# Rows folded before a sequence transform, and keys rounded without copies, in a chained attention and two-MLP kernel

## The edit

The rows of each batch are folded like the columns: row s and row 576 - s are added or subtracted, so that the transform over rows works on 289 rows in three tiles (64, 128, 97) instead of 576 in five. Rows 289 and up are stored in reverse inside their blocks of 64 (`token_order`; queries, mixing tables and the output are permuted on the host). The fold has three levels now: columns, then rows (against `fold_rev`, filled by five DMAs), then columns again. The high keys stand in both halves of `k_high` and the low keys replace them in the lower half of `k_low`, so the copies of keys are gone; queries are rounded before keys. `x_raw` is stored tile by tile, so that a batch moves to `x_flat` in two or three DMAs. The last pair's output transposes go behind the first L1132 products. The small tables are loaded before the last batch moves.

```diff
-        x_raw = sb("x_raw", [P, 2, PPB, NT, P], stack=weights_late)
-        fold_mid = sb("fold_mid", [P, PPB, 2, P], stack=weights_late)
+        x_raw = sb("x_raw", [P, 2, NT, PPB, P], stack=weights_late)
...
-        x_att = sb("x_att", [P, PAIRS, NT, P], stack=early)
+        x_att = sb("x_att", [P, PAIRS, FT, P], stack=early)
+        fold_mid = sb("fold_mid", [P, NT, PPB, P], stack=early)
+        fold_rev = sb("fold_rev", [P, FT, PPB, P], stack=early)
...
-            dve.wait_ge(rounded, 2 * (2 * p + h) + 1)
-            nc.vector.scalar_tensor_tensor(k_pair[0:HD, o, :], raw[0:HD, o, 0, :], SCALE,
-                                           k_pair[0:HD, o, :].bitcast(F32), ALU.mult, ALU.subtract
+            dve.wait_ge(rounded, 2 * (2 * p + h) + 2)
+            nc.vector.scalar_tensor_tensor(k_low[0:HD, o, :], raw[0:HD, o, 0, :], SCALE,
+                                           k_high[0:HD, o, :].bitcast(F32), ALU.mult, ALU.subtract
...
-                    sp.dma_start(k_mask[0:HD, o, :].bitcast(F32), k_pair[HD:P, o, :].bitcast(F32)
-                                 ).then_inc(high_copied[o], 16)
-                    sp.wait_ge(rounded, 2 * u + 2)
...
+                def reverse(b):
+                    if b == 0:
+                        sp.wait_ge(cleared, 1)
+                    sp.wait_ge(folded, FOLD_STEPS * b + FOLD_LEVEL)
+                    for dst, src in ((fold_rev[1:HD + 1, 0:2, :, :], fold_mid[0:HD, 3:5, :, :]),
+                                     (fold_rev[0:1, 0:2, :, :], fold_mid[P - 1:P, 3:5, :, :]),
+                                     (fold_rev[HD + 1:P, 1, :, :], fold_mid[HD:P - 1, 3, :, :]),
+                                     (fold_rev[HD + 1:fold_rows(2) - 1, 0, :, :], fold_mid[fold_rows(2):P, 2, :, :]),
+                                     (fold_rev[1:HD, 2, :, :], fold_mid[HD:P - 1, 4, :, :])):
+                        sp.dma_start(dst, src).then_inc(reversed_in, 16)
...
                 load_head(0)
                 load_head(1)
-                load_head(2)
-                load_values(0)
-                load_head(3)
-                load_values(1)
                 for u in range(UNITS):
                     copy_high(u)
+                    if u == 1:
+                        load_head(2)
+                        load_values(0)
+                        load_head(3)
+                        load_values(1)
...
-                    if b > 0 and n == 0:
+                    if b > 0 and n == 2:
                         flatten(b - 1)
+                    b, n = divmod(u - FOLD_FROM, 2 * PPB)
+                    if b >= 0 and n == 2:
+                        reverse(b)
...
                 flatten(B - 2)
-                flatten(B - 1)
                 for half in range(2):
                     after(sp, pv_done[half], PAIRS - 1)
-                for j in range(4):
-                    load_w2(j)
                 sp.dma_start(model[:, :, :], model_tab).then_inc(small_tables, 16)
                 sp.dma_start(nyquist[:, :], nyq_tab).then_inc(small_tables, 16)
                 sp.dma_start(batch_sel[:, :], sel_tab).then_inc(small_tables, 16)
+                flatten(B - 1)
+                reverse(B - 1)
+                for j in range(4):
+                    load_w2(j)
...
                     if n == 0:
                         pool.wait_ge(norm_done, PPB * (b + 1))
+                        nc.gpsimd.tensor_tensor(mid[:, 0:4:3, :, 0], x[:, 0:2, :, 0], x[:, 2:4, :, 0], ALU.add
+                                                ).then_inc(folded, 1)
+                        nc.gpsimd.tensor_tensor(mid[:, 1:3, :, 0], x[:, 0:2, :, 0], x[:, 2:4, :, 0], ALU.subtract
+                                                ).then_inc(folded, 1)
+                    if n < 3:
+                        tiles = (slice(3, 5), slice(1, 3), slice(0, 1))[n]
+                        low, high = x[:, 0:2, tiles, 1:P], x[:, 3:1:-1, tiles, P - 1:0:-1]
+                        nc.gpsimd.tensor_tensor(mid[:, 2:4, tiles, 1:P], low, high, ALU.subtract
+                                                ).then_inc(folded, 1)
+                        nc.gpsimd.tensor_tensor(mid[:, 0:2, tiles, 1:P], low, high, ALU.add).then_inc(folded, 1)
+                    elif n == 3:
+                        pool.wait_ge(reversed_in, 16 * REVERSE_DMAS * (b + 1))
+                        for a, c, op in ((0, 2, ALU.add), (2, 3, ALU.subtract), (3, 4, ALU.add)):
+                            nc.gpsimd.tensor_tensor(att[:, a:c, :, 0], lower[:, a:c, :, 0], upper[:, a:c, :, 0], op
+                                                    ).then_inc(folded, 1)
+                        nc.gpsimd.tensor_tensor(lower[:, 0:2, :, 1:P], lower[:, 0:2, :, 1:P], upper[:, 0:2, :, 1:P],
+                                                ALU.add).then_inc(folded, 1)
+                    elif n == 4:
+                        nc.gpsimd.tensor_tensor(lower[:, 2:4, :, 1:P], lower[:, 2:4, :, 1:P], upper[:, 2:4, :, 1:P],
+                                                ALU.subtract).then_inc(folded, 1)
+                        pool.wait_ge(folded, FOLD_STEPS * (b + 1) - 2)
                     else:
+                        low, high = lower[:, 0:4:2, :, 1:P], lower[:, 1:4:2, :, P - 1:0:-1]
+                        if n == 5:
+                            nc.gpsimd.tensor_tensor(att[:, 0:4:2, :, 1:P], low, high, ALU.add).then_inc(folded, 1)
+                        else:
+                            nc.gpsimd.tensor_tensor(att[:, 1:4:2, :, 1:P], low, high, ALU.subtract
+                                                    ).then_inc(folded, 1)
...
-                            nc.scalar.activation(y_even[:, m, S * b + HALF:S * b + S], src[:, HALF - 2:0:-1],
-                                                 ACT.Copy).then_inc(ev_even, 1)
+                            nc.scalar.activation(y_even[:, m, S * b + HALF:S * b + UPPER], src[:, S - UPPER + 1:HALF - 1],
+                                                 ACT.Copy)
+                            nc.scalar.activation(upper_blocks(y_even[:, m, S * b + UPPER:S * b + S]),
+                                                 upper_blocks(src[:, 1:S - UPPER + 1])[:, ::-1, :], ACT.Copy
+                                                 ).then_inc(ev_even, 1)
...
-                    pe.wait_ge(norm_done, PAIRS)
...
-                    for t in range(NT):
-                        rows = tile_rows(t)
+                    for t in range(FT):
+                        rows = fold_rows(t)
                         mm = nc.tensor.matmul(psum[6 + g][0:2, 0:HALF], mid[0:rows, 2 * g:2 * g + 2, 3, t, 0],
-                                              cos_seq[0:rows, t, :], start=t == 0, stop=t == NT - 1)
+                                              cos_seq[0:rows, t, :], start=t == 0, stop=t == FT - 1)
                     mm.then_inc(y_done, 1)
+                    if not g:
+                        pe_out_rows(pe, PAIRS - 1, free=())
```

More of the change, by code:

```diff
@@ L38 @@
 NT = 5
+FT = 3
 NEVEN = D // 4 + 1
@@ L68, in prob_start, with fold_rows, token_order @@
     return HD + sum(HD + P * n for n in range(1, t))
+def fold_rows(t):
+    return (HD, P, HALF - HD - P)[t]
+def token_order():
+    order = np.arange(S)
+    for c in range(4, S // HD):
+        a = max(HD * c, HALF)
+        order[a:HD * c + HD] = order[a:HD * c + HD][::-1].copy()
+    return order
 def transform_tables():
@@ L75, in transform_tables @@
     ang = 2 * np.pi * (np.outer(s, k) % S) / S
-    seq = np.zeros((2, P, NT, HALF), np.float32)
-    for t in range(NT):
-        rows, a = tile_rows(t), tile_start(t)
+    seq = np.zeros((2, P, FT, HALF), np.float32)
+    for t in range(FT):
+        rows, a = fold_rows(t), tile_start(t)
         seq[0, :rows, t] = np.cos(ang[a:a + rows])
@@ L121, in build @@
         operands.close()
-        cos_seq = sb("cos_seq", [P, NT, HALF], stack=early)
-        sin_seq = sb("sin_seq", [P, NT, HALF], stack=early)
+        cos_seq = sb("cos_seq", [P, FT, HALF], stack=early)
+        sin_seq = sb("sin_seq", [P, FT, HALF], stack=early)
         attention = ExitStack()
-        sb("raw_rest", [P, 2 * (SLOTS * S - NT * HALF)], stack=attention)
+        sb("raw_rest", [P, 2 * (SLOTS * S - FT * HALF)], stack=attention)
         q_pair = sb("q_pair", [P, SLOTS, S], F32R, stack=attention)
-        k_pair = sb("k_pair", [P, SLOTS, S], F32R, stack=attention)
+        k_high = sb("k_high", [P, SLOTS, S], F32R, stack=attention)
         q_mask = sb("q_mask", [P, SLOTS, S], F32R, stack=attention)
-        k_mask = sb("k_mask", [P, SLOTS, S], F32R, stack=attention)
+        k_low = sb("k_low", [P, SLOTS, S], F32R, stack=attention)
         v_sb = sb("v_sb", [P, 2, NT, P], stack=attention)
@@ L173, in build @@
         load_v = [sem(f"load_v{i}") for i in range(2)]
-        tables_in, mix_in, xf_in, stored = map(sem, ("tables_in", "mix_in", "xf_in", "stored"))
+        tables_in, mix_in, xf_in, reversed_in, stored = map(
```

(87 more changed lines are left out.)

9 lines of the change are left out of this document (3 added, 6 removed).

## What the kernel has to compute

```python
# B, H, S, D = 4, 8, 576, 64; d_model = 512, hidden 2048, all float32
scores = q @ k.T / sqrt(D), masked by blocks of 64 rows (block_i >= block_j)
attn = softmax(scores) @ v                     # heads side by side: x is [4, 576, 512]
u = x + real(fft(fft(x, axis=1), axis=2))      # first over the 576 rows, then over the 512 columns
y = u + relu(layernorm(u) @ w_ch1) @ w_ch2
z = y + (y.T @ U @ V).T                        # mixing over the rows, rank 32
out = z + relu(z @ moe2_w_ch1) @ moe2_w_ch2
```

## Where the time went without the edit

| | before |
|---|---|
| median of 3 runs | 1113.85 us |
| profiled execution: its time, its span | 1114.33 us, 1112.4 us |
| TensorE matmul busy | 1089.9 us (98%) |
| VectorE busy | 393.1 us (35%) |
| ScalarE busy | 489.9 us (44%) |
| GpSimd busy | 669.0 us (60%) |
| granted TensorE clock | full speed in all 40 slices |
| chain that ended last | TensorE 96%, DMA 2%, VectorE 1% |

### Its profile

One profiled execution on the slowest core, in us unless ns is written; L12 is line 12 of the kernel. 1 busy time (PEld: TensorE's weight loads), 2 busy tenths in 40 slices (PEclk: granted clock), 3 DMA queues, 4 the chain that ended last, 5 costly groups with the idle time before them and its releaser, 6 DMA issues.

```text
span 1112.4 us, 17722 instructions
## 1 busy us (share of the span) xinstructions
PE 1089.9 (98%) x6100; PEld 948.8 (85%) x6100; DVE 393.1 (35%) x778; ACT 489.9 (44%) x1078; POOL 669.0 (60%) x597
## 2 busy tenths in 40 slices
PE   4999999999999999999999999999999999999998
PEld 3888887668999999899998996899999999999897
DVE  5898995345323222232232114233112121121211
ACT  5777775123443444344433433344434434444432
POOL 6578985433666666566665662465655665566564
PEclk9999999999999999999999999999999999999999
DMA  9769876801000000000000431000000000000000
GB/s 268 206 206 233 224 181 158 275 17 48 1 1 1 1 1 1 1 0 0 0 0 0 133 126 45 1 1 29 1 1 29 1 29 0 0 28 0 29 1 29
DMA packets 34219, 64.01 MB, mean 58 GB/s; under 512 B 3494, under 2 KB 12712, under 8 KB 34152
## 3 DMA queue, kind: packets, MB, share of 16 engines
q1 hardware_dynamic: 34072, 62.84, 19.8%
q10 hardware_dynamic: 80, 0.29, 0.1%
HBM read 44.25 MB, written 4.72 MB: 44 GB/s over the span
## 4 chain that ended last, share of the span: by engine, by line
PE 96%; DMA 2%; DVE 1%; SPq 1%; issue 0%; POOL 0%; ACT 0%; DVEq 0%; POOLq 0%
PE banks_ps L501 36%; PE banks_ps L515 36%; PE banks_ps L269 5%; PE banks_ps L400 4%; PE banks_ps L1144 4%; PE banks_ps L349 3%; PE banks_ps L1163 2%; PE banks_ps L639 2%; PE banks_ps L530 1%; DMA q_mask<-q_pair 1%; PE banks_ps L343 1%; PE banks_ps L1166 1%; PE banks_ps L421 1%; SPq L699 1%; PE banks_ps L1132 0%; DMA raw<-kq 0%
## 5 line engine op out<-in xcount | busy, mean ns | idle before, releaser
L555 POOL TENSOR_TENSOR w_lo<-w_raw,w_hi 128x512 fp32r<-128x512 f32 x192 | 248.8, 1296 | 266.5 <-ACT w_hi L551 266.5
L586 DVE SCALAR_TENSOR_TENSOR h_lo<-banks_ps,h_hi 128x384 fp32r<-128x384 f32 x192 | 107.0, 557 | 545.3 <-ACT h_hi L582 545.3
L564 POOL TENSOR_TENSOR w_lo<-w_raw,w_hi 128x512 fp32r<-128x512 f32 x192 | 247.4, 1289 | 42.5 <-ACT w_hi L560 41.2
L501 PE MATMUL banks_ps<-inT_hi,w_hi 128*128 128x384 f32 x768 | 260.6, 339 | 0.0
L501 PE MATMUL banks_ps<-inT_hi,w_lo 128*128 128x384 f32 x768 | 258.7, 337 | 0.0
L501 PE MATMUL banks_ps<-inT_lo,w_hi 128*128 128x384 f32 x768 | 257.8, 336 | 0.0
L515 PE MATMUL banks_ps<-w_hi,h_lo 128*128 128x512 f32 x576 | 227.8, 396 | 0.0
L515 PE MATMUL banks_ps<-w_lo,h_hi 128*128 128x512 f32 x576 | 227.4, 395 | 0.0
L515 PE MATMUL banks_ps<-w_hi,h_hi 128*128 128x512 f32 x576 | 224.9, 390 | 0.0
L582 ACT ACTIVATE h_hi<-banks_ps 128x384 fp32r<-128x384 f32 x192 | 94.5, 492 | 265.2 <-PE banks_ps L501 265.2
L560 ACT ACTIVATE w_hi<-w_raw 128x512 fp32r<-128x512 f32 x192 | 121.0, 630 | 155.5 <-PE banks_ps L515 155.5
(11 more groups left out here) (98 smaller groups left out, 1104.4 us busy)
## 6 DMA issues: line engine op xcount, KB each, us to landing
raw<-kq SPq DMA_DIRECT2D x32, 576.0 KB, 5.5
v_sb<-v_tiles SPq DMA_DIRECT2D x16, 320.0 KB, 5.8
k_mask<-k_pair SPq DMA_DIRECT2D x32, 144.0 KB, 4.3
q_mask<-q_pair SPq DMA_DIRECT2D x32, 144.0 KB, 5.0
w_raw<-w1a SPq DMA_DIRECT2D x16, 256.0 KB, 5.6
w_raw<-w2a SPq DMA_DIRECT2D x16, 256.0 KB, 5.7
w_raw<-w1b SPq DMA_DIRECT2D x16, 256.0 KB, 2.6
w_raw<-w2b SPq DMA_DIRECT2D x16, 256.0 KB, 2.9
```

Source lines behind the costliest of these rows:

```text
L501: m = nc.tensor.matmul(hid_ps[r][:, 0:CN], a[:, r, kd, :], b[:, parity, kd, :], start=kd == 0 and b is inT_hi and a is w1_hi, stop=kd == K ...
L555: nc.gpsimd.tensor_tensor(w1_lo[:, slab % 2, :, :], w1_raw[:, slab, :, :], w1_hi[:, slab % 2, :, :].bitcast(F32), ALU.subtract).then_inc(w ...
L564: nc.gpsimd.tensor_tensor(w2_lo[:, slab % 2, :], w2_raw[:, slab, :], w2_hi[:, slab % 2, :].bitcast(F32), ALU.subtract).then_inc(w2_lo_done, 1)
L586: nc.vector.scalar_tensor_tensor(h_lo[:, slab % 2, :], hid_ps[slab % 2][:, 0:CN], 0.0, h_hi[:, slab % 2, :].bitcast(F32), ALU.max, ALU.sub ...
```

## On the chip

New time over old: 1.0236, so slower.

The changed kernel takes 1140.88 us, the median of 4 runs (1139.52 to 1141.78), against 1114.06 us for the kernel before on the same chip. The ratio is 1.0236 (95% interval 1.0218 to 1.0255): slower by about 27 us, where 20 us less were forecast.

The account below looks back on a forecast made before the run. The prediction took TensorE to set the time where the change acts. It summed 20.2 + 3 + 1.5 - 4 - 1, about 20 us less, to 1093.5 us, with a range of 1088 to 1100 us.

Parts of the forecast that it names:

- the stall of TensorE behind GpSimd in the second transform: Second transform: TensorE runs four of nine tiles ahead, to about 210 us, then waits for GpSimd's additions; 4 us lost.
- The strongest way to end slower: GpSimd behind in every batch: 7 us lost in each of three and at the end, about 1118 us; slower: chance 0.03.
- GpSimd free near 213 us: Last batch's fold: GpSimd finishes near 213 us, while its second-transform additions fall due near 206 us.
- The first level: Last batch's fold on GpSimd: the first of three levels takes about 7.5 us.
- the passes of 762 columns: Fold on GpSimd: a pass of 762 columns put at 1.85 us, from 1.26 us for 508.
- 20.2 us from three tiles instead of five, at an unchanged price per product: First transform, main term: each half gives back 9.05 + 1.07 us on TensorE, 20.2 us for both.
- 3 us from the start: Before the first product: queries rounded first, no key copies, fewer loads queued; 3 us gained.
- 1 us lost in attention: Attention stage: GpSimd has more work and waits for the row reversal; 1 us lost.
- 1.5 us from the output transposes behind the first products: Last pair's output transposes behind the Nyquist products hide the 1.14 us wait for normalized rows; 1.5 us gained.
- the forecast's terms without the stall: Gains of 20.2, 3 and 1.5 us less 1 us in attention, leaving out the 4 us stall.

Follow-up runs that it names:

- attention eased: Changed kernel with folds behind the row reversal one head later and last pair's values loaded before the tables: 1133.14 us; with nine odd-part buffers too, 1095.78 us.

## Afterwards

### Why the prediction was wrong

**The main cause.** In the transform over columns (the second transform) of the first two batches, TensorE waited 5.77 us for GpSimd, its granted clock fell from 1.00 to 0.50 (1.2 of 2.4 GHz), and it stayed there for some 73 us, from 222 us to about 296 us, while TensorE was busy throughout. With nine buffers instead of two for the results that GpSimd still has to add, so that the wait does not arise, the changed kernel took 1102.25 instead of 1140.88 us: 38.6 us, of which 5.8 are the wait and some 33 the half clock. The trace gives the same by parts: five tiles of the second transform took 14.0 us where they take 7.5 at full clock (6.5 lost), the other half's first transform 30.9 instead of 16.5 (14.4 lost), its second transform 27.2 instead of 14.8 (12.3 lost), and 0.7 at the MLP's start, 33.9 in all.

The Trainium skill, "TensorE: Matmul & The Clock Gate", Part 1: The HAM clock gate, says that TensorE's clock drops to half when it has been idle. The trace agrees: 0.50 behind the 5.77 us of waiting, 1.00 without it. The same section says that sustained activity brings the full clock back. Here the measurement decides otherwise: TensorE was 100% busy from 236 to 294 us at 0.50. The section also puts the ramp back to the full clock at less than 1% of a typical kernel's span. Here the low clock cost some 33 of 1141 us, 2.9%.

**Why the clock stayed low.** The wait alone costs less: put into the kernel before by idle additions on GpSimd, where the first transform still has five tiles, 5.35 us of waiting cost 13.8 us in all (1128.15 against 1114.36), because the clock was back within the first products of the next first transform. The changed kernel with four buffers kept the low clock in three of four executions (1134.8 to 1137.95 us), in the profiled one behind a wait of only 3.12 us; the fourth took 1107.31 us at a mean granted clock of 0.994, so it is not certain each time. What differs is shown by taking the changed kernel's products over all 128 rows of each tile instead of 64, 128 and 97, the rest as it was: 1113.94 us instead of 1140.88, with the clock back at about 241 us, behind a wait that was even longer (9.0 us). Of these 26.9 us some 6 are the products' own price, 1.47 instead of 1.86 us per group of six at full clock. In the kernel before with the wait of 5.35 us, cutting the tiles to at most 96 rows put the return off from 2 to 16 us into the first transform.

So the partly filled tiles that folding leaves are what kept the clock low through the first transform of the other two batches. The second transform behind it, whose products are those of the kernel before, then ran all its 27.2 us at 0.50 as well; in an execution with attention eased the clock came back in the middle of it. How much is the rows as such and how much the pace of the products, which the full rows also quicken, was not separated: the cut in the kernel before left the pace at full clock unchanged (2.90 us per group of ten) and cost only some 7 us.

Point by point:

- *The step that failed:* the stall of TensorE behind GpSimd in the second transform, "then it stalls some 4 us". That GpSimd would be late, that two buffers let TensorE run four tiles ahead, and that it would then wait, was right; the wait was 5.77 us. But it was priced as idle time alone. At a granted clock of 0.50 the work behind it cost some 33 us more, a term that the forecast put at nothing, and the sign of the forecast hung on that. The strongest way to end slower was sought in GpSimd's load in attention instead, and was not it.
- *GpSimd free near 213 us:* it was 220.6 us. Its last fold began at 197.2 us, since attention ended later than forecast, and the reversed rows took 8.95 us of waiting instead of 5. The first level (6.6 us against 7.5) and the passes of 762 columns (1.80 us against 1.85) were near.
- *20.2 us from three tiles instead of five, at an unchanged price per product:* nearly right where the clock was full. With nine buffers, and with the folds taken later and the last pair's values loaded earlier in attention, each half took 1.65 + 14.83 us instead of 2.7 + 22.63, so 17.7 us for both. The price per record rose from 0.283 to 0.309 us (14.83 us by 48), which took 2.5 us.
- *3 us from the start:* TensorE did start 5.35 us earlier (9.22 against 14.57), but pair 0 then waited for other things, and the last value products of its iteration started at 26.38 instead of 27.80 us: 1.4 us were left.
- *1 us lost in attention:* too little. The last value products started at 189.19 instead of 185.26 us; 3.64 us of it was TensorE's wait for the last pair's values, whose load stood behind the row reversal and the tables in the queue. Behind that wait too the granted clock was 0.50, for 3.4 us, and the products took 4.34 instead of 2.95 us. Taking the folds behind the reversal one head later and loading these values before the tables gave 4.3 us back at full clock (1099.81 to 1095.51 us, profiled executions with nine buffers); the medians differ by 6.5 us, and by 7.7 us with two buffers, but the clock differs there too.
- *1.5 us from the output transposes behind the first products:* the wait of 1.14 us is gone from TensorE's waits, as forecast; what lies between the last value products and the main products, apart from those of the Nyquist column, fell from 2.46 to 0.69 us.

Without the wait, and with attention eased, the kernel takes 1095.78 us, 18.5 us less than before, where the forecast's terms without the stall come to 23.7 us. That this lies near the forecast of 20 us less is in part luck: the gains were smaller, and this kernel has no stall. The change as it stands loses by what one wait set off.

### What to carry to other kernels

When a change shortens the work of the engine that sets the time, look for the first place where it now overtakes a slower engine, and price the wait there twice: as idle time, and as the work behind it at the lower clock. A few more buffers at that place can be worth far more than the wait (38.6 us for a wait of 5.8 us here). And a tile that uses fewer rows was not cheaper here: products over 96 instead of 128 rows took the same 2.90 us per group of ten, products over 64, 128 and 97 rows in turn took 1.86 us per group of six against 1.47 over 128 rows each. After a fall of the clock, it came back within 4 us of the products over 128 rows, and not in 31 us of the others (profiled executions).

### What the runs showed of the hardware that was not expected

- TensorE stayed at a granted clock of 0.50 for some 73 us while 100% busy, and multiplying rows of zeros besides made the kernel 27 us faster (1113.94 against 1140.88 us), some 6 of them by a lower price per product at full clock.
- Products over 64, 128 and 97 rows in turn are slower than products over 128 rows each, at full clock too: in the timelines six records of the changed kernel start 1.86 us apart (209.01 less 207.15 us), with all rows 1.47 us (244.05 less 242.58 us). The Trainium skill, "TensorEngine Tiling (Array Packing)", Tiling Modes, says that changing the tiling mode drains TensorE, and lists modes of 64 and of 128 rows; that fits, but no run here separates it from other causes.
